# Moving the state's products of an attention chunk behind its cross terms

## What was changed

The state's products of a chunk are issued behind the cross terms and the key transposes, directly ahead of the values' products. The wait for the state's copy stands ahead of the cross terms now; the wait for `VD` stays with the state's products. ScalarE's order is as it was.

```diff
                 if more:
                     scores(n + 1, (c + 1) % NC)
-                pe.wait_ge(s_vd, n + 1)
-                if c > 0:
-                    pe.wait_ge(s_st, (b * (NC - 1) + c) * 2)
-                if c < NC - 1:
-
-
-                    for h in range(H):
-                        last = mm(bank[STB][DH * (h % 2):DH * (h % 2) + DH, (h // 2) * DH:(h // 2 + 1) * DH],
-                                  KV[c][:, 0, h, :], VD[c % 3][:, h, :], start=(c == 0 and h < 2), stop=True,
-                                  skip_group_check=True)
-                    last.then_inc(s_stp, 1)
                 pe.wait_ge(s_x, n + 1)
                 dst = bank[OB[c % 2]]
                 if c > 0:
+                    pe.wait_ge(s_st, (b * (NC - 1) + c) * 2)
                     for g in range(G):
...
                 if n + 2 < NC:
                     keys(n + 2)
+                pe.wait_ge(s_vd, n + 1)
+                if c < NC - 1:
+
+
+                    for h in range(H):
+                        last = mm(bank[STB][DH * (h % 2):DH * (h % 2) + DH, (h // 2) * DH:(h // 2 + 1) * DH],
+                                  KV[c][:, 0, h, :], VD[c % 3][:, h, :], start=(c == 0 and h < 2), stop=True,
+                                  skip_group_check=True)
+                    last.then_inc(s_stp, 1)
                 pe.wait_ge(s_pt, n * 2 + 2)
```

## The program it belongs to

```python
B, H, S, DH = 4, 8, 576, 64
scores = q @ k.transpose(0, 1, 3, 2) / sqrt(DH)
Dmat = where(rel >= 0, gamma[:, None, None] ** rel, 0.0)   # gamma: one number per head
attn = (scores * Dmat) @ v                                 # (B, H, S, DH)
x = attn.transpose(0, 2, 1, 3).reshape(B * S, H * DH)      # 2304 tokens x 512
x = moe(x)    # dense: all 8 experts for all tokens, balanced gates
out = moe2(x) # one expert for each token
```

## Baseline

| what | us |
|---|---|
| time, median of 3 runs (1892.37 to 1897.29) | 1895.86 |
| span of the profiled execution | 1894.3 |
| TensorE busy | 1873.1 (99%) |
| first product of the first mixture of experts starts at | 92.83 |
| from 12 to 93 us: scores, line 1488 | 21.6 |
| values' products, line 1521 | 21.1 |
| cross terms, line 1514 | 18.7 |
| state's products, line 1504 | 13.9 |
| TensorE idle ahead of these four | 1.4, 3.2, 1.1, 0.4 |

### Profiler output for the unedited kernel

The page is one execution under the profiler, slowest core; times in us unless marked ns, Lnnn a source line. Parts: engine busy times, 40 slices in busy tenths (PEclk is TensorE's granted clock), DMA queues, the critical chain, the costliest instruction groups (busy, mean ns, idle before and its releaser), DMA issues. The chain is left out here.

```text
span 1894.3 us, 30597 instructions
## 1 busy us (share of the span) xinstructions
PE 1873.1 (99%) x10814; PEld 1680.8 (89%) x10814; DVE 1205.8 (64%) x2201; ACT 650.2 (34%) x1135; POOL 1089.1 (57%) x910
## 2 busy tenths in 40 slices
PE   8999999999999999999999999999999999999997
PEld 7789989999999999999999999999999999888997
DVE  3886665555667777776556677877656565533533
ACT  3443343333334333333333433333333333323221
POOL 5866666666678657666667876766766663111111
PEclk8999999999999999999999999999999999999999
DMA  8724444454444222222212122221233222412752
GB/s 231 202 67 151 157 159 152 150 170 160 152 157 145 67 67 84 67 84 67 66 66 67 67 78 67 85 75 59 90 101 106 96 69 106 151 37 84 258 174 67
DMA packets 124548, 211.37 MB, mean 112 GB/s; under 512 B 9054, under 2 KB 58974, under 8 KB 124448
## 3 DMA queue, kind: packets, MB, share of 16 engines
q1 hardware_dynamic: 119408, 194.52, 31.5%
q0 software_dynamic: 5040, 15.51, 2.4%
HBM read 161.86 MB, written 49.19 MB: 111 GB/s over the span
## 5 line engine op out<-in xcount | busy, mean ns | idle before, releaser
L1262 DVE SCALAR_TENSOR_TENSOR acc<-bank,Pw,acc 128x512 f32<-128x512 f32 x516 | 386.0, 751 | 233.7 <-PE bank L1582 222.1
L1582 PE MATMUL bank<-W2H,HL 128*128 128x512 f32 x1152 | 450.1, 391 | 0.0
L1581 PE MATMUL bank<-W2L,HH 128*128 128x512 f32 x1152 | 450.0, 391 | 0.0
L1580 PE MATMUL bank<-W2H,HH 128*128 128x512 f32 x1152 | 449.3, 390 | 0.5 <-DVE acc L1256 0.5
L595 POOL TENSOR_TENSOR W1L<-w1raw,W1H 128x512 fp32r<-128x512 f32 (+1 forms) x190 | 191.7, 1031 | 327.1 <-ACT W1H L763 327.1
L1557 PE MATMUL bank<-XHa,W1H 128*128 128x384 f32 x960 | 321.2, 335 | 0.4 <-DVE c L1235 0.2
L1561 PE MATMUL bank<-XHa,W1L 128*128 128x384 f32 x960 | 320.8, 334 | 0.0
L1559 PE MATMUL bank<-XLa,W1H 128*128 128x384 f32 x960 | 320.7, 334 | 0.0
L786 ACT ACTIVATE HH<-c 128x384 fp32r<-128x384 f32 x288 | 150.6, 526 | 488.6 <-PE bank L1582 324.2
L1582 PEld LDWEIGHTS bank<-W2H,HL 128*128 128x128 f32 x1152 | 216.2, 188 | 45.3
L1580 PEld LDWEIGHTS bank<-W2H,HH 128*128 128x128 f32 x1152 | 216.4, 188 | 43.1 <-DVE acc L1256 0.7
(11 more groups left out here) (212 smaller groups left out, 2892.1 us busy)
## 6 DMA issues: line engine op xcount, KB each, us to landing
w1raw<-in_moe_w SPq DMA_DIRECT2D x96, 512.0 KB, 4.3
w2raw<-in_moe_w SPq DMA_DIRECT2D x96, 512.0 KB, 3.4
sorted_rows<-blank SPq DMA_DIRECT2D x147, 257.0 KB, 3.6
Wa<-in_moe_w SPq DMA_DIRECT2D x7, 2048.0 KB, 8.2
Wb<-in_moe_w SPq DMA_DIRECT2D x7, 2048.0 KB, 9.7
QK<-qk SPq DMA_DIRECT2D x20, 384.0 KB, 5.0
KV<-kv SPq DMA_DIRECT2D x20, 384.0 KB, 6.6
nxt<-sorted_rows POOLq DMA_DIRECT2D x23, 257.0 KB, 3.0
```

The lines of the kernel that those rows point to most:

```text
L1262: ins = nc.vector.scalar_tensor_tensor(tile, psum, weight, tile, ALU.mult, ALU.add)
L1580: mm(dst, HH[:, h, tok], W2H[s][:, m, :], start=(m == 0), stop=False)
L1581: mm(dst, HH[:, h, tok], W2L[s][:, m, :], start=False, stop=False)
L1582: last = mm(dst, HL[:, h, tok], W2H[s][:, m, :], start=False, stop=(m == 1))
```

## On the chip

Run time stayed within half a per cent, up by 0.21%.

The changed kernel takes 1898.76 us (median of 20 runs, 1893.81 to 1904.61), the kernel before 1896.29 us (20 runs): a ratio of 1.0021, 95% interval 1.0011 to 1.0031. The change made the kernel slower by 0.2%: 2.5 us between the medians, some 4 us by the ratio.

A forecast was written before the change was run, and what follows sets the result against it. It took TensorE to bound the attention (about 92 of 1895 us). Saving 2.4 us and giving back 1 us made about -1.4 us, 0.07%: 1894.5 us predicted, between 1890.0 and 1899.0 us.

The forecast's parts named there:

- a gain of 2.4 us: TensorE's attention, 4 x 4 inner chunks: one change of product shape less in each, 16 x 0.15 us saved.
- a loss of 1 us: First batch, at most four chunks: new waits of the next scores for the transposed keys' copy, put at 1 us.
- one change of shape less saves 0.15 us a chunk: TensorE, inner chunks: state's products take 0.61 us before cross terms, 0.46 directly before values' products; the difference is saved.
- the keys are late by up to 0.8 us a chunk: First batch: keys' copy ready 1.6 us after the values' products begin, next scores due after 0.81 us.
- most of it hides: First batch: where TensorE runs slowly (scores 1.60 us against 0.92), most of the new wait of up to 0.8 us hides.
- the keys are already waited for: First chunk of the first batch: the scores behind it wait for the keys anyway; no size given.
- strongest way to the other side: New waits of 0.8 us in all four chunks, 3.2 us, plus some 2 us of slow rate: 1899 us; no own chance.
- savings reach the end undiminished: Behind the attention: the mixtures, also TensorE's, should start earlier by the 2.4 us saved.

## Review

### Why the prediction was wrong

It forecast 1.4 us faster, by a gain of 2.4 us and a loss of 1 us. The kernel became slower: 1898.76 us, a ratio of 1.0021 (1.0011 to 1.0031). The time lay just inside the range given, 1890 to 1899 us, on the other side of no change; that it lay inside is no merit of the sum.

**The main cause.** In the first batch ScalarE copies the state ahead of the transposed keys, and takes its instructions in order. With the state's products moved to the end of a chunk, the keys' copy had to wait for them, and the next scores for the keys: the waits of the scores for that copy rose from 1.4 us in one chunk to 4.5 us in four (2.17, 0.73, 0.82, 0.82). With only these two copies turned round on ScalarE, and TensorE's order as changed, the waits fell to 0.7 us and the ratio to 0.9999 (0.9987 to 1.001). With the change in the first batch alone the kernel was slower too (1.0038, from 1.0023 to 1.0053, six runs), with it in the other three batches alone no loss showed (1.0005, from 0.9993 to 1.0018).

**That one change of shape less saves 0.15 us a chunk: right.** A chunk with all four blocks went from 3.08 to 2.94 us, and its state's products from 0.61 to 0.52 us once the values' products, on the same tile, followed them. This agrees with the Trainium skill, page "TensorEngine Tiling (Array Packing)", section "Key Properties", by which a change of the tiling mode drains TensorE; the page has no price for it, and no row here shows the drain itself. Sixteen such chunks are the forecast's 2.4 us. It took the start of a weight load (55.72 us) for that of the values' products (55.77), so its 0.46 and 0.81 us are 0.51 and 0.76; their sum, and with it the 0.15, is the same.

**That the keys are late by up to 0.8 us a chunk: right in size.** The forecast worked out 0.8 us from the two copies' lengths; TensorE stood idle for 0.73 to 0.82 us. From one block of scores to the next a chunk with such a wait took 4.31 us against 3.56 before, with the 0.15 us saved in it.

**That most of it hides, and that it comes to 1 us: the step that failed.** The forecast took two discounts.

- In the first chunk "the keys are already waited for", so it counted nothing there. But that wait starts when the state is done, and the state's products now stood behind key transposes that waited 1.41 us for memory. The next scores came 1.2 us later, counted from the first scores (7.92 against 6.72 us). This figure is of one pair of profiles and not firm: in four others the same stretch took 8.24 and 8.56 us with the first chunk in the old order, 6.61 and 8.89 with it in the new one, and 12 runs with the change in the first chunk alone, each brought to the same granted clock (0.9955) along a fitted line, took no longer than the kernel before (1896.1 against 1896.2 us).
- TensorE's half rate was to hide most of the others. Before, half rate (a block of scores takes 1.60 us and not 0.92) held from about 22 to 32 us, over two chunks of the first batch. After, it held from 15 to about 20 us and ended before the wait in question; all three waits were paid in full, 2.4 us. These are firm: each was 0.82 us again in the profiles with the change in the first batch alone and in its chunks 2 to 5 alone.

So the term of 1 us was 3.6 us in this pair of profiles: 1.2 + 0.73 + 0.82 + 0.82. Against 2.4 us saved that is 1.2 us slower; the three firm waits alone use up the whole saving. The forecast's strongest way to the other side, all of the waits (3.2 us) plus some 2 us of more half rate, 1899 us, had the waits right; its half rate is not shown.

**From 1.2 us to the measured 0.2%: a lower clock goes with it, and its cause is open.** The mean granted clock is 0.9939 over 20 runs of the changed kernel and 0.9954 over 52 of the kernel before. Within kernels, 0.001 of clock goes with 1.29 us, so this is some 2 us; brought to the same clock the change costs 1.4 us (1897.6 against 1896.2 us, standard errors 0.3 and 0.2), close to the 1.2 us of the sum.

That the low clock comes from the long first wait was argued and is not shown. For it: the change in the first chunk alone had 0.9939 and in the first batch alone 0.9933; with the wait cut to 0.82 us, by loading ScalarE's table at the start, it was 0.9952, with 0.74 us by the keys' copy first 0.9957, and with the change in the first batch's other chunks alone 0.9958. Against it: the standard errors are 0.0004 to 0.0008, the change in batches 2 to 4 alone, with the first chunk as before, had 0.9946, and the two profiled runs themselves have as much half rate up to 96 us (a clock of 0.95 in both). Short waits did not spare a run either: with the keys' copy first, the scores behind the wait of 0.74 us took 1.49 us, and with the change in batches 2 to 4 alone the clock from 12 to 22 us was 0.50. Which run falls to half rate, and where, stays open.

**That savings reach the end undiminished: not shown.** With the first batch in the old order, 12 x 0.15 = 1.8 us were to be gained, and the ratio was 1.0005. At equal clock it is 1 us (1895.2 against 1896.2 us, standard errors 0.5 and 0.2). In that run's profile the attention's last cross terms waited 1.40 us (1.05 in the kernel before) for a state's copy that stood behind ScalarE's split of the mixture's first weights, which waits for GpSimd. That is 0.35 us of the difference at most; the rest stays open.

A rival that no run took apart: TensorE stands still in places for no reason that the profile shows. Up to the mixture these gaps come to 4.4 us after the change and to 4.0 and 3.9 us with the keys' copy ahead of the state's and with ScalarE's table loaded early, two kernels that have the same order on TensorE; to 1.8 us in the kernel before, and to 0.2 to 1.9 us in the other four, gaps ahead of the first key transposes left out. They are not what turning the two copies round took away, for they are there with it as well. They may take part of the gain.

### What to carry to other kernels

Moving a block on one engine moves the moment at which its consumers on other engines may start; if a consumer runs its instructions in order, everything behind that moment is late too. After such a move, go through each consumer's instruction order and put the copies in the order in which their inputs now come: here two swapped copies brought the time from 1.0021 back to 0.9999. Price a new wait in full: the stretch of slow clock, or the wait already there, that seems to hide it can move or grow with the change. And take the cost from the runs: a single pair of profiles scattered here by more than the effect.

### What was not expected of the hardware

- ScalarE's table load (1.28 us) stands behind the first instruction's wait and not at the program's start. One early copy of a single element moved it from 12.26 us to 0.93 us, and took the first wait from 2.17 to 0.82 us.
- The mean clock of single runs lies between 0.988 and 0.999 in kernels of nearly the same length, and 0.001 of it goes with 1.29 us. Effects of 1 to 2 us drown in that: six runs of one kernel spread over 12 us (1894.25 to 1906.59).
- TensorE's gaps with no releaser (0.2 to 2.1 us) are tied to the count of its instructions. All but those ahead of the first key transposes fall behind the first 440, 1450, 1702, 1956, 2210 or 2460 matmuls and weight loads, to within 2, in all eight profiles, whatever block stands there: steps of 250 to 254, or four of them. Which of these places has a gap, and how long it is, changes from profile to profile. Behind 2210, after the change and with ScalarE's table loaded early:

```profile
71.94 0.41 PE L1488 MATMUL bank<-QT,QK 64*96 64x96 f32 x3 [2.10 <-issue]
...
68.94 0.41 PE L1489 MATMUL bank<-QT,QK 64*96 64x96 f32 x3 [1.57 <-issue]
```

  What the engine does there was not tried.
